# When GpSimd forms the mask's threshold: as soon as the scores are taken, or behind the mask of the unit before

### What does this kernel compute?

```python
# q, k, v: (4, 8, 576, 64); tau = 0.02
scores = (1 / sqrt(64)) * q @ k.T
thresh = max(scores, axis=-1) - tau
scores = where(scores >= thresh, scores, -1e9)
attn = exp(scores - max(scores)); attn = attn / (sum(attn) + 1e-9)
x = (attn @ v)                       # as (2304, 512)
h = x @ w_in;  x = (h * clip(h + 3, 0, 6) / 6) @ w_out     # 512 -> 2048 -> 512
h = x @ w_in2; out = (h - tanh(h)) @ w_out2
```

### What was edited?

The threshold of unit u+1 waited for the mask of unit u-1, whose column of `thresh` it writes over (beside the scores of u+1 being taken). Now it waits for the mask of unit u. All else stays: the order of instructions on each engine, the buffers and the operations.

```diff
             def threshold(unit, side):
 
                 pool.wait_ge(s_taken, unit + 1)
-                if not (isinstance(unit, int) and unit < 2):
-                    pool.wait_ge(masked, unit - 1)
+                if not (isinstance(unit, int) and unit < 1):
+                    pool.wait_ge(masked, unit)
                 pool.tensor_tensor(thresh[:, side:side + 1], neg_max[:, side:side + 1], tau_abs, ALU.add
                                    ).then_inc(thresh_ready, 1)
```

### What did one profiled run look like?

How to read it: one execution, slowest core, us unless ns; L and a number is a source line. 1 busy time by engine, 2 the same in 40 slices (tenths; PEclk the granted TensorE clock), 3 DMA queues, 4 the chain that set the end, 5 groups by cost and what they waited for, 6 DMA issues and landing times.

```text
span 1095.4 us, 23756 instructions
## 1 busy us (share of the span) xinstructions
PE 1079.9 (99%) x8896; PEld 906.2 (83%) x8896; DVE 592.0 (54%) x1235; ACT 524.3 (48%) x961; POOL 442.6 (40%) x472
## 2 busy tenths in 40 slices
PE   7999999999999999999999999999999999999998
PEld 4666666666679999888899988899988889988897
DVE  5888888888864434534534545733543533543311
ACT  5777777777764434433433544533332332432322
POOL 3666556566653444343435345222121222212222
PEclk9999999999999999999999999999999999999999
DMA  6755756566577876785786698774474564555261
GB/s 173 212 175 176 208 160 192 170 207 196 152 245 282 286 277 235 267 306 195 265 307 233 222 372 287 238 273 168 169 271 144 200 234 180 183 212 202 88 220 58
DMA packets 82006, 236.72 MB, mean 216 GB/s; under 512 B 7424, under 2 KB 11520, under 8 KB 79872
## 3 DMA queue, kind: packets, MB, share of 16 engines
q1 hardware_dynamic: 81920, 235.56, 63.1%
HBM read 187.83 MB, written 47.71 MB: 215 GB/s over the span
## 4 chain that ended last, share of the span: by engine, by line
PE 88%; DVE 5%; ACT 4%; issue 2%; SPq 0%; DMA 0%; DVEq 0%; ACTq 0%
PE h_ps L683 29%; PE y_ps L733 18%; PE y_ps L737 18%; PE turned L651 5%; PE scores L632 5%; PE turned L612 5%; PE h_ps L710 4%; DVE probs L1015 4%; ACT expo L843 2%; PE turned L605 1%; PE scores L626 1%; ACT probsT L860 1%; ACT slot L910 0%; DVE probs L1006 0%; PE turned L616 0%
## 5 line engine op out<-in xcount | busy, mean ns | idle before, releaser
L580 POOL TENSOR_TENSOR g_lo<-g,g_hi 128x512 fp32r<-128x512 f32 (+1 forms) x160 | 186.8, 1189 | 510.3 <-ACT g_hi L935 510.3
L683 PEld LDWEIGHTS h_ps<-x_ops,slot 128*128 128x128 f32 x2688 | 339.0, 191 | 11.4
L683 PE MATMUL h_ps<-x_ops,slot 128*128 128x256 f32 x2688 | 342.1, 283 | 0.0
L1015 DVE SCALAR_TENSOR_TENSOR probs<-probs,thresh,expo 128x576 f32<-128x576 f32 x144 | 135.8, 943 | 18.6 <-ACT expo L843 16.9
L529 POOL TENSOR_TENSOR thresh<-neg_max,consts 128x1 f32<-128x1 f32 x144 | 87.8, 610 | 99.8 <-DVE probs L1006 99.8
L843 ACT ACTIVATE expo<-probs,neg_max 128x576 f32<-128x576 f32 x144 | 111.3, 773 | 33.2 <-DVE probs L1015 24.6
L733 PE MATMUL y_ps<-g_hi,wout_lo 128*128 128x512 f32 (+1 forms) x320 | 119.4, 373 | 0.0
L733 PE MATMUL y_ps<-g_hi,wout_hi 128*128 128x512 f32 (+1 forms) x320 | 119.4, 373 | 0.0
L733 PE MATMUL y_ps<-g_lo,wout_hi 128*128 128x512 f32 (+1 forms) x320 | 119.1, 372 | 0.0
L1006 DVE TENSOR_SCALAR_CACHE_REDUCE probs<-scores,consts 128x576 f32<-128x576 f32 x144 | 116.3, 808 | 0.8 <-issue 0.3
L860 ACT ACTIVATE probsT<-turned 128x512 f32<-128x512 f32 (+1 forms) x144 | 93.8, 652 | 44.6 <-PE turned L616 15.8
(11 more groups left out here) (89 smaller groups left out, 1343.8 us busy)
## 6 DMA issues: line engine op xcount, KB each, us to landing
slot<-ws SPq DMA_DIRECT2D x80, 1024.0 KB, 5.3
slot<-ws SPq DMA_DIRECT2D x64, 768.0 KB, 6.8
ws<-slot SPq DMA_DIRECT2D x16, 1024.0 KB, 5.2
ws<-prep SPq DMA_DIRECT2D x16, 1024.0 KB, 9.4
v_nat<-v_dram SPq DMA_DIRECT2D x16, 520.0 KB, 5.3
w_block<-w_in_dram SPq DMA_DIRECT2D x32, 256.0 KB, 5.4
wout_raw<-w_out_dram SPq DMA_DIRECT2D x32, 256.0 KB, 4.8
x_raw<-kT_dram SPq DMA_DIRECT2D x32, 144.0 KB, 4.6
```

The lines of the kernel that those rows point to most:

```text
L580: pool.tensor_tensor(g_lo[:, q % 2, fi, 0:width], g[:, fi, 0:width], g_hi[:, q % 2, fi, 0:width].bitcast(F32), ALU.subtract).then_inc(g_lo ...
L683: last = pe.matmul(h_ps[:, bank, 0:HALF_T], slot[:, q % 3, wp, a, kb * P:(kb + 1) * P], x_ops[:, b, xp, kb * HALF_T:(kb + 1) * HALF_T], st ...
L1015: dve.scalar_tensor_tensor(p, p, thresh[:, side:side + 1], expo[:], ALU.is_le, ALU.mult).then_inc(masked, 1)
```

### What were the times without the change?

| | |
|---|---|
| Time, median of 3 runs | 1098.14 us (1097.58 to 1098.17) |
| The profiled execution's own time | 1097.18 us |
| Its span in the profile | 1095.4 us |
| TensorE busy, share of the span | 1079.9 us, 99% |
| VectorE busy | 592.0 us, 54% |
| ScalarE busy | 524.3 us, 48% |
| GpSimd busy | 442.6 us, 40% |
| Granted TensorE clock | 1.00 of full speed |
| Threshold (L529), 144 times | 87.8 us, mean 610 ns |
| Mask (L1015), 144 times | 135.8 us, mean 943 ns |
| Exponential (L843), 144 times | 111.3 us, mean 773 ns |

### What was expected?

Attention was taken as bound by TensorE following itself, elsewhere by mask, exponential, mask. Two chained masks, each half to all of 0.22 us longer over 15 pairs, add 3.3 to 6.6 us, taken as 5: 1103 us, range 1098.3 to 1107.5 us.

### Faster or slower?

Run time went up by 0.66%.

The kernel takes 1104.97 us with the change (1104.91 to 1105.47, 4 runs) against 1097.86 us without it (1097.24 to 1098.17, 4 runs): a ratio of 1.0066, 95% interval 1.0049 to 1.0084, or 7.1 us more. The profiled execution took 1104.99 us, its span is 1103.2 us.

What follows compares the result with a forecast made beforehand.

Steps and rivals of the forecast that it cites:

- The threshold gains and loses nothing by itself: In the attention's mask-exponential-mask stretch, the threshold, ready about 0.3 us after the mask, stays hidden behind the 0.79 us exponential.
- The large operation starts 0.22 us later: GpSimd's big operation behind the threshold starts about 0.22 us later (0.19 + 0.03) and so ends later.
- The next mask pays half to all of that delay: VectorE's mask overlapping GpSimd's delayed big operation lengthens by half to all of 0.22 us.
- Two such masks of each pair lie on the chain: Two stretched masks per pair of heads, at 0.99 and 1.08 us, reach the end; over 15 pairs 3.3 to 6.6 us.
- nothing is given back: In the attention, the delay of the two chained masks is not recovered later in the pair, since TensorE follows directly.
- only these two count: Only the chained mask stretch can reach the end; in most of a pair TensorE follows itself without a gap.
- The strongest way to the other side: Thresholds no longer slipping ahead of masks give some 0.03 us on three chained masks per pair, about 1096.7 us.

### Why was the prediction right?

The main cause of the 7.1 us is that the threshold now stands in front of GpSimd's large operations just when these may start, so that they start and end 0.1 to 0.2 us later, and VectorE's next mask, which cannot work while such an operation runs, ends later by as much: its mean went from 943 to 1038 ns with the same work. With the threshold late only at the steps where no large operation follows, the kernel took 1098.03 us beside 1097.53 us for the kernel before, a ratio whose interval holds 1. With the thresholds as before and a spare operation of their size in front of the large ones, it took 1102.15 us, 4.6 us more.

The prediction was slower by about 5 us, 1103 us; measured were 1104.97 us. Its steps:

- The threshold gains and loses nothing by itself, as it had been held until the mask's end anyway and is hidden behind the exponential. Right: in the changed kernel the masks waited for the threshold once, for 0.6 us, and the threshold's fall from 610 to 189 ns moved nothing where no large operation follows.
- The large operation starts 0.22 us later. Right for the normalization: 0.30 us behind the mask instead of 0.08 us. Too much for the weight splits, 0.28 us instead of 0.15 us (218.03 to 218.31, and 213.22 to 213.37 before): their threshold had been done ahead of time, so they waited for the mask itself, and now follow a threshold that does.
- The next mask pays half to all of that delay. It pays all: a mask that overlaps a large operation ends some 0.61 us behind that operation's end. Half was read from one mask whose overlap of 0.36 us cost it 0.18 us, but about 0.2 us of a mask's start are free and come off once; every further delay is paid in full. The mask behind the normalization grew by 0.21 us (0.98 to 1.19), the one behind the first split by 0.13 to 0.14 us (1.07 to 1.20 or 1.21). The two errors nearly cancel, which is luck.
- Two such masks of each pair lie on the chain, over 15 pairs, and nothing is given back. With the late threshold in front of these two operations alone, the kernel took 1102.48 us, 4.95 us more, while its masks grew by 5.1 us in sum. That the two masks lie on the chain was right, and their sum, by the luck above, too.
- The step that failed is that only these two count. TensorE was taken to follow itself over the other steps with room to spare. With the late threshold in front of the other three operations alone the kernel took 1099.34 us, 1.8 us more. Most of the 8.0 us by which its masks grew in sum was hidden indeed, but not the growth of the mask behind the weight sums: in the kernel before VectorE ran without idle time from the copy ahead of that mask to the next unit's mask, and the copy behind it began only 0.05 us (in every other pair 0.07 us) behind the end of the TensorE product that it takes. There was next to no room. That mask grew by 0.11 and 0.15 us in turn, and the pairs by about 0.09 and 0.16 us. Another 0.6 us lies in the last pair, where more large operations follow one another. Together these are, within the scatter of the runs, the 2 us by which the forecast fell short.
- The strongest way to the other side was that thresholds slipping in ahead of a mask hold it up, while the large operations' delay hides under the exponential. The first half is there but small: masks without a large operation took 0.817 us on average instead of 0.825 us, a gain of 0.008 us where 0.03 us was reckoned. The second half is not: the mask ends behind the large operation, whether the exponential is ready or not.

### What carries over to other kernels?

A tiny operation put in front of a large one on the same engine delays the large one from the moment at which both may start; where the tiny one had been done early, or had been held up until the same moment anyway, moving it brings nothing and this delay is all that remains. When two engines exclude each other, look at when the operation ends that got in first: the other's end follows it at a fixed distance, here 0.61 us, and the slowdown is the difference of those ends, not a share of the overlap. Work that is off the chain of waits has only as much room as the trace shows ahead of it; sum the delays of those stretches too, and ask which one takes the chain over. A chain that stays on one engine does not say that another has room beside it: here VectorE worked without idle time next to TensorE for 3.7 us of each pair, and a mask that grew by 0.11 us in it cost 0.08 us.

### What did the runs show of the hardware that was not expected?

- The exclusion leaves a constant distance: across both traces a mask that ran into a large GpSimd operation under way ended 0.60 to 0.69 us behind it, for operations of 0.73 us (the sums) as for those of 1.28 us. A mask alone takes 0.82 us, so about 0.2 us of its recorded time fall beside GpSimd's operation at no cost.
- The recorded duration of an operation holds the time for which it is shut out: the threshold's median was 704 ns among the 144 of the kernel before and 189 ns in the changed kernel, for the same 128 elements. A mean over such a group says little of the operation's own cost.
